# Recurrence products in halves of 64 tokens, an unmasked look-ahead copy, and zero fills on another engine

## The edit

The products L, RV, RU, LV and TA are computed for tokens 0 to 63 and 64 to 127 apart: each half writes its own 64 partitions of the bank, and reads 64 columns of weights. The tiles lmat and tinv keep 64 columns instead of 128. The masks of RV and RU are applied in two operations of 64 partitions each; that of L in one operation with half the elements. The copy of N into nstage loses its mask and moves from VectorE to ScalarE. The fills of kb, tinv and carry move from GpSimd to ScalarE, with rvmat and rumat filled too. The loads of vtok and pack2 are issued at later ticks.

```diff
-    BY_ACT = ("TR", "LV", "TA", "ST", "WT")
+    BY_ACT = ("TR", "LV", "N", "TA", "ST", "WT")
...
-            load_vtok(0)
-            for q in range(P2):
-                load_values(q)
             for k in ticks:
+                if k == -LEAD + 8:
+                    load_vtok(0)
+                    load_values(0)
+                if k in (-LEAD + 12, -LEAD + 13):
+                    load_values(k + LEAD - 11)
...
                 for x in prep_units(k - 2):
                     scale_keys(x)
-                    if x == G * B - 1:
-                        nc.gpsimd.memset(kb[:, :, :, :, :], 0.0).then_inc(zeroed, 1)
-                        nc.gpsimd.memset(tinv[:, :, :], 0.0).then_inc(zeroed, 1)
-                        nc.gpsimd.memset(carry[:, 0, :, :], 0.0).then_inc(zeroed, 1)
...
(scores, and reads in the same way)
-                mm(cols(o, P, nh, P), l, r, start=True, stop=True).then_inc(full, 1)
+                for t in HALVES:
+                    m = mm(o[t, 0:nh * T2].rearrange("p (n w) -> p n w", w=T2), l[:, t], r[:, :, t], start=True, stop=True)
+                m.then_inc(full, 1)
...
(values)
-                    m = mm(o[:, j, :], lmat[:, m_ % 2, j, :], vtok[:, u % 2, b, hd:hd + D], start=True, stop=True)
+                    for t in HALVES:
+                        m = mm(o[t, j, :], lmat[t, m_ % 2, j, :], vtok[t, u % 2, b, hd:hd + D], start=True, stop=True)
...
(solve)
-                    m = mm(o[:, j, :], tinv[:, matrix(m_) + j, :], alv[:, m_ % 2, j, :], start=True, stop=True)
+                    for t in HALVES:
+                        m = mm(o[t, j, :], tinv[t, matrix(m_) + j, :], alv[t, m_ % 2, j, :], start=True, stop=True)
...
(ScalarE)
+                for f in small_units(k):
+                    ...
+                    cp(nstage[:, f % RING, 0:nh, :], o, ACT.Copy).then_inc(free_a, 1)
...
+                    if f == G * B - 1:
+                        zero(tinv[:, :, :].rearrange("p x t -> p (x t)"))
+                        zero(kb[:, :, :, :, :].rearrange("p r x j e -> p (r x j e)"))
+                        zero(carry[:, 0, :, :].rearrange("p x e -> p (x e)"))
+                        zero(rvmat[:, :, :, :].rearrange("p r j t -> p (r j t)"))
+                        zero(rumat[:, :, :, :].rearrange("p r j t -> p (r j t)"))
...
(VectorE, the masks of RV and RU)
-                o = got(step)[:, 0:nh * P].rearrange("p (j t) -> p j t", t=P)
-                v.tensor_tensor(dst, o, cmask[:, :].unsqueeze(1).to_broadcast([P, nh, P]), ALU.mult).then_inc(free_v, 1)
+                o = got(step)[:, 0:nh * T2].rearrange("p (j t) -> p j t", t=T2)
+                for t in HALVES:
+                    m = v.tensor_tensor(dst[t, :, t], o[t], cmask[t, :].unsqueeze(1).to_broadcast([T2, nh, T2]), ALU.mult)
+                m.then_inc(free_v, 1)
```

More of the change, by code:

```diff
@@ L24 @@
 CW = C + 2
+T2 = 2 * C
 HEADS = [3, 3, 2]
@@ L67, in recurrence @@
 def recurrence(nc, sems, em1, em2, rz, wz, vn, consts, xt_dram, tri_dram, inv_dram):
-    cmask_d, cmask32_d, bd_d, hm_d, id_d, ones_d = consts
+    cmask_d, bd_d, hm_d, id_d, ones_d = consts
     CC = CPB * CW
@@ L112, in recurrence @@
         vtok = sb("vtok", [P, 2, B, DM])
-        tinv = sb("tinv", [P, B * H, P])
+        tinv = sb("tinv", [P, B * H, T2])
         mats = sb("mats", [P, C, C])
@@ L123, in recurrence @@
         alv = sb("alv", [P, 2, 3, 2 * D])
-        lmat = sb("lmat", [P, 2, 3, P])
+        lmat = sb("lmat", [P, 2, 3, T2])
         rvmat = sb("rvmat", [P, RING, 3, P])
@@ L134, in recurrence @@
         ystage = sb("ystage", [P, 3, P])
-        cmask = sb("cmask", [P, P])
-        cmask32 = sb("cmask32", [P, C])
+        cmask = sb("cmask", [P, T2])
         bd = sb("bd", [P, 3 * D])
@@ L170, in state @@
             return stt[0:RW[g], n % 2, c - 1, 0:RW[g]]
-        def heads(t):
-            return t.rearrange("p (j x) -> p j x", x=D)
+        HALVES = [slice(0, T2), slice(T2, P)]
         INV_TICKS = 7
@@ L227, in load_tinv @@
                 else:
-                    sp.wait_ge(zeroed, 2)
+                    sp.wait_ge(zeroed, 1)
                 xs = slice(B * H0[g], B * (H0[g] + HEADS[g]))
@@ L231, in load_tinv @@
                     q = slice(c * C, (c + 1) * C)
-                    sp.dma_start(tinv[q, xs, q], inv_dram[u % 2, xs, c, :, :].rearrange("x s t -> s x t"))\
+                    sp.dma_start(tinv[q, xs, c % 2 * C:c % 2 * C + C], inv_dram[u % 2, xs, c, :, :].rearrange("x s t -> s x t"))\
                       .then_inc(tinv_in[g], 16)
@@ L236, in _ @@
             load_keys(0)
-            sp.dma_start(hm[0:3 * D, :], hm_d).then_inc(hm_in, 16)
-            sp.dma_start(cmask32[:, :], cmask32_d).then_inc(hm_in, 16)
+            sp.dma_start(hm[:, :], hm_d).then_inc(hm_in, 16)
             load_decay(1)
@@ L264, in _ @@
                     u, g, b = unit(f)
-                    sp.wait_ge(free_v, v_pos["N", f] + 1)
+                    sp.wait_ge(free_a, a_pos["N", f] + 1)
                     sp.dma_start(tri_dram[u % 2, matrix(f):matrix(f) + HEADS[g], :, :].rearrange("x s t -> s x t"),
@@ L294, in _ @@
         def _(pool):
-            pool.wait_ge(hm_in, 2 * 16)
+            pool.wait_ge(hm_in, 16)
             def spread(dst, src, g):
@@ L486, in reads @@
                 from_v(("U", y))
-                mm(cols(o, P, nh, P), nut[0:R, y % 2, :], rmask[0:R, y % PR, 0:nh, :], start=True, stop=True)\
-                    .then_inc(full, 1)
+                for t in HALVES:
+                    m = mm(o[t, 0:nh * T2].rearrange("p (n w) -> p n w", w=T2), nut[0:R, y % 2, t], rmask[0:R, y % PR, 0:nh, t],
+                           start=True, stop=True)
+                m.then_inc(full, 1)
             def outputs(y):
@@ L513, in _ @@
                     pe.wait_ge(consts_in, 3 * 16)
-                    pe.wait_ge(zeroed, 3)
+                    pe.wait_ge(zeroed, 5)
                 if live(a):
@@ L549, in _ @@
             cp = nc.scalar.activation
-            act.wait_ge(hm_in, 2 * 16)
+            act.wait_ge(hm_in, 16)
             def got(step):
@@ L554, in got, with zero @@
                 return rot[pos[step] % RING]
+            def zero(t):
+                cp(t, hm[:, 0:1].to_broadcast(list(t.shape)), ACT.Copy, scale=0.0).then_inc(zeroed, 1)
             for k in range(-LEAD - 1, NUNIT + 3):
@@ L560, in _ @@
                     R, nh = RW[g], HEADS[g]
-                    if a == 0:
-                        act.wait_ge(zeroed, 1)
                     o = got(("TR", a))[:, 0:3 * R].rearrange("p (n j e) -> p n j e", n=3, e=D)
@@ L571, in _ @@
                     cp(alv[:, m_ % 2, 0:nh, D:2 * D], o, ACT.Copy).then_inc(free_a, 1)
+                for f in small_units(k):
+                    u, g, b = unit(f)
+                    nh = HEADS[g]
+                    o = got(("N", f))[:, 0:nh * C].rearrange("p (j t) -> p j t", t=C)
+                    if f >= RING:
+                        act.wait_ge(n_out[f % RING], f // RING * 16)
+                    cp(nstage[:, f % RING, 0:nh, :], o, ACT.Copy).then_inc(free_a, 1)
+                if live(m_):
+                    u, g, b = unit(m_)
+                    R, nh = RW[g], HEADS[g]
                     o = got(("TA", m_))[:, 0:2 * R].rearrange("p (j n e) -> p n j e", n=2, e=D)
@@ L650, in _ @@
                 a, s, y, n = k, k - 2, k - 3, next(iter(prep_units(k)), -1)
-                if k == -LEAD:
-                    dve.wait_ge(hm_in, 2 * 16)
                 if k == 0:
                     dve.wait_ge(consts_in, 3 * 16)
+                    dve.wait_ge(zeroed, 5)
                 if live(s):
@@ L663, in _ @@
                     u, g, b = unit(a)
-                    masked(lmat[:, a % 2, 0:HEADS[g], :], ("L", a), HEADS[g])
-                for f in small_units(k):
-                    u, g, b = unit(f)
                     nh = HEADS[g]
[L668 to L672, removed]
+                    o = got(("L", a))[:, 0:nh * T2].rearrange("p (j t) -> p j t", t=T2)
+                    v.tensor_tensor(lmat[:, a % 2, 0:nh, :], o, cmask[:, :].unsqueeze(1).to_broadcast([P, nh, T2]), ALU.mult)\
+                     .then_inc(free_v, 1)
                 if live(s):
@@ L1398, in program @@
         recurrence(nc, sems, ins["em1"], ins["em2"], ins["rz"], ins["wz"], ins["vn"],
-                   [ins[n] for n in ("cmask", "cmask32", "bd", "hm", "ident", "ones_at")], xt, tri, inv)
+                   [ins[n] for n in ("cmask", "bd", "hm", "ident", "ones_at")], xt, tri, inv)
         mixers(nc, sems, xt, *[ins[n] for n in ("wqkvg", "wo", "wt1", "wt2", "wc1", "wc2")],
@@ L1404, in host_consts @@
 def host_consts():
-    s, t = np.meshgrid(np.arange(P), np.arange(P), indexing="ij")
+    s, t = np.meshgrid(np.arange(P) % T2, np.arange(T2), indexing="ij")
     cmask = ((s // C == t // C) & (s < t)).astype(np.float32)
-    cmask32 = (np.arange(P)[:, None] % C < np.arange(C)[None, :]).astype(np.float32)
     r = np.arange(3 * D)
```

(4 more changed lines are left out.)

## The computation

```python
def _attn_ref(r, k, v, w, a, b):
    ...
    for t in range(S):
        ...
        y[:, :, t] = np.einsum('bhd,bhde->bhe', rt, state)
        Sa = np.einsum('bhde,bhe->bhd', state, at)
        state_decay = state * wt[:, :, None, :] - np.einsum('bhd,bhe->bhde', Sa, bt)
        state = state_decay + np.einsum('bhd,bhe->bhde', vt, kt)
    return y

def reference(**kwargs):
    attn_out = _attn_ref(**attn_kwargs)
    x = attn_out.transpose(0, 2, 1, 3).reshape(B, S, H * D)
    x = _moe_ref(x=x, **moe_kwargs)
    return _moe2_ref(x=x, **moe2_kwargs)
```

## The kernel as it stood

| what | value |
|---|---|
| median of 3 runs | 1471.84 us |
| profiled execution, own time | 1469.52 us |
| profiled execution, span | 1467.7 us |
| TensorE busy, 0 to 80 us | 10.19 us |
| TensorE busy, 80 to 120 us | 38.47 of 40 us |
| TensorE busy, 120 to 400 us | 279.09 of 280 us |
| TensorE busy, 400 to 680 us | 279.14 of 280 us |
| TensorE busy, 680 to 780 us | 68.49 of 100 us |
| VectorE busy, 120 to 400 us | 168.74 us |
| ScalarE busy, 120 to 400 us | 91.99 us |
| GpSimd busy, 120 to 400 us | 155.00 us |
| mean granted TensorE clock, 120 to 680 us | 1.00 |

### Its profile

How to read it: one execution, slowest core, us unless ns; L and a number is a source line. 1 busy time by engine, 2 the same in 40 slices (tenths; PEclk the granted TensorE clock), 3 DMA queues, 4 the chain that set the end, 5 groups by cost and what they waited for, 6 DMA issues and landing times. The chain is left out here.

```text
span 1467.7 us, 28757 instructions
## 1 busy us (share of the span) xinstructions
PE 1303.8 (89%) x11000; PEld 1140.4 (78%) x11000; DVE 732.4 (50%) x2037; ACT 464.5 (32%) x1255; POOL 310.5 (21%) x533
## 2 busy tenths in 40 slices
PE   1079999999999999999747689999989999999999
PEld 0058888888888888888646578888889898889898
DVE  6965656665665544444346644554245534455211
ACT  3132333333333322222144334333234324333211
POOL 5346626626626516300000000000000000000000
PEclk9999999999999999999765699999999999999999
DMA  7354254253263241210023110000100001000000
GB/s 182 66 123 100 61 119 89 74 118 84 74 131 77 63 96 32 70 40 19 27 79 95 61 33 1 10 1 10 42 1 10 10 1 42 10 1 10 10 10 18
DMA packets 115733, 77.13 MB, mean 53 GB/s; under 512 B 80921, under 2 KB 105617, under 8 KB 115601
## 3 DMA queue, kind: packets, MB, share of 16 engines
q1 hardware_dynamic: 115601, 75.30, 21.0%
HBM read 61.12 MB, written 14.16 MB: 51 GB/s over the span
## 5 line engine op out<-in xcount | busy, mean ns | idle before, releaser
L908 PE MATMUL bank<-us,wc 128*128 128x256 f32 x1152 | 159.7, 294 | 4.3 <-DVE qks L1290 4.3
L908 PEld LDWEIGHTS bank<-us,wc 128*128 128x128 f32 x1152 | 149.7, 198 | 5.8 <-DVE qks L1290 4.7
L908 PE MATMUL ybank<-wc,h 128*128 128x320 f32 x864 | 146.4, 317 | 0.0
L908 PEld LDWEIGHTS ybank<-wc,h 128*128 128x128 f32 x864 | 131.9, 192 | 0.2
L1180 ACT ACTIVATE prob<-sbank,nm 128x128 f32<-128x128 f32 (+5 forms) x96 | 60.9, 635 | 209.3 <-DVE nm L1318 209.3
L1331 DVE SCALAR_TENSOR_TENSOR h<-bank,h 128x512 fp32r<-128x512 f32 x72 | 49.5, 691 | 151.3 <-ACT h L1187 151.1
L1028 PE MATMUL bank<-val,probt 128*128 128x64 f32 x672 | 93.7, 283 | 17.5 <-issue 8.0
L1028 PEld LDWEIGHTS bank<-val,probt 128*128 128x128 f32 x672 | 89.7, 205 | 21.8 <-issue 9.4
L299 POOL TENSOR_TENSOR amask<-pack,hm 120x384 f32<-120x384 f32 (+1 forms) x72 | 54.5, 758 | 208.9 <-PE rot L403 208.7
L460 PEld LDWEIGHTS cbank<-stt,phi 120*120 120x120 f32 (+1 forms) x408 | 54.1, 171 | 54.4 <-DVE stt L645 46.7
L645 DVE SCALAR_TENSOR_TENSOR stt<-cbank,total,bd 120x120 f32<-120x120 f32 (+1 forms) x216 | 69.9, 324 | 48.1 <-PE cbank L460 46.5
(11 more groups left out here) (137 smaller groups left out, 2829.7 us busy)
## 6 DMA issues: line engine op xcount, KB each, us to landing
pack<-in_em SPq DMA_DIRECT2D x12, 720.0 KB, 6.7
pack<-in_em SPq DMA_DIRECT2D x18, 480.0 KB, 4.5
rmask<-in_rz SPq DMA_DIRECT2D x48, 180.0 KB, 2.7
vtok<-in_vn SPq DMA_DIRECT2D x6, 640.0 KB, 7.5
out<-yst SPq DMA_DIRECT2D x24, 160.0 KB, 1.9
mats<-tri_scratch SPq DMA_DIRECT2D x6, 512.0 KB, 4.1
invs<-in_ident SPq DMA_DIRECT2D x6, 512.0 KB, 7.3
inv_scratch<-invs SPq DMA_DIRECT2D x6, 512.0 KB, 2.7
```

The costliest lines, as they stand in the source:

```text
L908: m = nc.tensor.matmul(o, l, rr, start=first and n == 0, stop=last and n == len(pairs) - 1)
```

## Timing with the edit

Change in run time: +7.7%.

The changed kernel takes 1590.85 us (median of five runs, 1581.69 to 1708.51) against 1471.84 us: slower, with a ratio of 1.0773 (95% interval 1.0733 to 1.0813). The profiled execution took 1647.85 us with a span of 1646.1 us; the ratio rests on the three shorter runs (1581.69 to 1590.85 us), of which no trace was taken, so what follows reads from the profiled execution where the time went, and takes the size from the ratio.

A forecast was written before the change was run, and what follows sets the result against it. The prediction took TensorE's work in the recurrence as the bound, until the state-step chain ends last. From 1472 us it subtracted 43 us for 72 units and 5 us at the start, giving 1424 us, range 1392 to 1452.

The forecast's parts named there:

- TensorE has no gap, so its work sets the pace: In the recurrence TensorE is busy 558 of 560 us, so its savings shorten a unit until the state-step chain ends last.
- Column tiles overlap, so a pair of halves costs 0.5 to 0.6 us instead of 0.85: Score products, three times a unit: two overlapping halves of 192 columns save 0.3 us each.
- 0.15 us less: Solve, and values likewise: twelve records on a quarter of the array instead of six, 0.15 us less each per unit.
- The way to slower that was named: Halves do not overlap; some 18 more matmuls a unit at 0.02 us cost 26 us, giving 1493 us; slower 0.08.
- 0.6 us a unit reach the end, 43 us in all: Recurrence: of 1.2 us TensorE saving per unit, 0.6 us shortens the unit, 43 us over 72 units.
- The gain of 0.16 us at the first product was counted as 0.35: First score product of a unit: 0.35 us of the 0.6 us counted as reaching the end.
- that mask in the chain: VectorE's rvmat mask ahead of the third state step's multiply: 0.56 us becomes two operations, about 0.6 us together.
- The start comes 5 us earlier: At the start, later value loads and fills on ScalarE bring the first inversion about 5 us forward.
- the two smaller terms: The forecast's two savings: 43 us over 72 units in the recurrence and about 5 us at the start.

## Afterwards

### Why the prediction was wrong

The main cause of the slowdown is TensorE's clock. Before the change the recurrence ran at the full level, 2.4 GHz, from about 110 us on; with the products in halves, TensorE was granted 1.2 GHz for 427 us of the profiled recurrence. A tick, one round of the program with about one unit's work, takes 16.90 us at that level and 9.68 us at the other when it works on three heads (width 120); a narrow tick (width 80) of the kernel with values and solve whole again took 12.09 and 7.30 us. By estimate, then, 427 us at the low level cost between 427 x (1 - 7.30/12.09) = 169 and 427 x (1 - 9.68/16.90) = 182 us, and the profiled spans differ by 1646.1 - 1467.7 = 178.4 us. By the medians of the timed runs the loss is 119 us; no trace of the shorter runs was taken.

That the halves of the score products (the three triangular products of a unit) bring it was shown from both sides. With them whole and values and solve in halves, the clock held and the kernel took 1498 us; with values and solve whole and the score products in halves, the clock fell again and the kernel took 1722 us (1643 in its fastest run). That it is the clock and not the work was shown by adding work: four useless matmuls a tick on the whole array held the clock at 1.00 and brought the kernel from 1591 to 1524 us.

Point by point:

- *TensorE has no gap, so its work sets the pace.* Right for the kernel before, but a bound by an engine's work is also a bound by its clock, and the sum of the prediction put the clock at nothing, without a reason. This is the step that failed. The page of the profile before the change already showed that the clock moves: its digits were 5 to 7 in the four slices from about 700 to 840 us, with TensorE partly busy.

```profile
PE   1079999999999999999747689999989999999999
PEclk9999999999999999999765699999999999999999
```

  The Trainium skill's page "TensorE: Matmul & The Clock Gate" says in Part 1 that the default state is throttled and that "activity releases the throttle". In this case being busy by the profile was not enough: TensorE showed 197.00 of 197 us busy from 106 to 303 us and stayed at the low level.
- *Column tiles overlap, so a pair of halves costs 0.5 to 0.6 us instead of 0.85.* Right: 0.55 us. Solve went from 0.83 to 0.63 us where 0.15 us less was counted. The way to slower that was named, halves that do not overlap at 0.02 us for each added matmul record, did not happen; 0.02 us is a price that no run here shows.
- *0.6 us a unit reach the end, 43 us in all.* Wrong in size: 0.1 us, at the full clock, or 7 us in all. Starts of the state steps (the four matmuls a unit that carry the state from chunk to chunk) tell where it went. Before (timeline of TensorE, one tick of width 120):

```profile
238.32 0.53 PE L387 MATMUL rot<-ident,pack 120*128 120x120 f32 x3
...
239.28 0.45 PE L460 MATMUL cbank<-carry,phi 120*120 120x120 f32 x2
...
240.62 0.47 PE L460 MATMUL cbank<-stt,phi 120*120 120x120 f32 x2
240.92 0.82 PE L403 MATMUL rot<-rmask,pack 120*128 120x384 f32 x2
241.58 0.41 PE L460 MATMUL cbank<-stt,phi 120*120 120x120 f32 x2
...
242.64 0.47 PE L460 MATMUL cbank<-stt,phi 120*120 120x120 f32 x2
...
248.10 0.53 PE L387 MATMUL rot<-ident,pack 120*128 120x120 f32 x3
```

  From the first step to the second, on to the third and on to the fourth it took 1.34, 0.96 and 1.06 us; after the change 1.18, 0.90 and 1.24 us (starts at 304.35, 305.53, 306.43, 307.67). The gain of 0.16 us at the first product was counted as 0.35. The third gap grew by 0.18 us: VectorE's mask of the second score product (rvmat), in two operations, takes 0.72 us instead of 0.56, begins at 306.52 and holds back the multiply of the state to 307.27. The prediction saw that mask in the chain and put it at 0.6 us, but still counted a gain behind it. Each change from a whole-array step to a tiled product costs as well: the score product follows the state step by 0.40 us (305.53 to 305.93), before by 0.30 (240.62 to 240.92). The Trainium skill's page "TensorEngine Tiling (Array Packing)", Key Properties, says that switching the tiling mode drains TensorE; the 0.1 us here agrees with it, though no run separates it from the second half's weight load.
- *The start comes 5 us earlier.* Wrong in sign: the first inversion began at 48.47 us instead of 44.28. The prediction read a VectorE copy of 5.69 us beside a fill on GpSimd as what held the start. But before the change the load of the inversion's first matrix (invs), issued at 37.04 us, landed at 44.24 us, just ahead of the inversion, so clearing VectorE alone could not bring it forward. On ScalarE the fills stand ahead of the last look-ahead copy, which the change put on the same engine: it came at 38.96 us instead of 33.33, and the chain of transfers and inversion hangs on it. With all products whole and only these moves kept, the kernel took 1479.5 us against 1473.1.

So the two smaller terms would have missed as well: 7 us gained and about 6 us lost at the start make, by estimate, 1471 us without any fall of the clock, outside the range of 1392 to 1452 us.

What stays open is what in the column tiles lowers the clock. It is not TensorE's busy time and not the waits between matmuls: the kernel with whole score products was idle more (7 of 220 us) and kept it. It is not the number of columns alone: with each score product as one whole-array matmul of 192 columns (half of the products left out) the kernel took 1472 us. Four useless matmuls a tick on 64x64 tiles left the kernel at 1611 us, but their ticks are longer as well (10.66 us at the full clock), and in the profiled run the clock fell once inside the recurrence, for 41 us, against four times in the changed kernel: work in small tiles helped the clock too, if less than work on the whole array. How the two are weighed was not shown. All nine falls inside the recurrence, of the three profiled kernels that had any, came while units of two heads (width 80) were under way; what it is in those units was not tested.

### What to carry to other kernels

When TensorE is the busy engine, ask what a smaller or narrower form of its work does to the granted clock, and look for it in the rate of matmuls, not in the busy share: packing work into tiles of the array saved 0.3 us per product and cost a factor of about 1.7 on every tick in the stretches at the low level. Before counting a saving between steps of a chain that goes back and forth between two engines, lay the other engine's work into the shortened gap: a mask split in two ate it. Work moved to an idle engine still stands in that engine's order; ask what small, urgent instruction comes behind it.

### What the runs showed of the hardware

- TensorE can be busy all the time by the profile and stay at half clock: 1438 matmul records in 197 us at 197.00 us busy, 7.3 per microsecond, against 11.8 at the full level. The clock column read 1.00 there, because the trace's clock record begins only at about 299 us.
- Useless whole-array matmuls can shorten a kernel: four a tick made it 67 us faster. The same four on a quarter of the array did not, though in the profiled run the clock fell less with them than without.
- On VectorE two operations of 64 partitions by 192 took 0.72 us, where one of 128 by 384 took 0.56 us: half the elements in two operations cost 0.16 us more.
